# An attention, gated feed-forward and slot-expert chain on one core: the norms directly behind their scores, the transposes three slots behind

## The edit

Two edits in `program_steps`. In the list of a turn, the norms' part moves from behind Q and K to directly behind the scores. In the placing, a PT part has to stand at least three slots behind the latest `before` instead of one, and a norm part no longer moves `before`. The x of tile 4, the first that holds tokens of the second batch, is put one slot ahead of its gate group instead of two. The computation and the sizes of all instructions stay.

```diff
-TURN = """PT PdT | PVd PV0 PV1 pool_V+ | S0+ S1+ Sd+ mx0+ mxd+ mx1+ exd+ ex+ | Q++ | K++ | norm+ norm_d+"""
+TURN = """PT PdT | PVd PV0 PV1 pool_V+ | S0+ S1+ Sd+ mx0+ mxd+ mx1+ exd+ ex+ | norm+ norm_d+ | Q++ | K++"""
...
     for i in range(1, tiles):
 
-        put(place_of[("gate", (i, 0))] - 2 if i < t0 else place_of[("gate", (t0 - 1, 0))] + i - t0, ("xs", i))
+
+        put(place_of[("gate", (i, 0))] - (1 if i == batch_tokens // P else 2) if i < t0
+            else place_of[("gate", (t0 - 1, 0))] + i - t0, ("xs", i))
...
-            if part[0][0] in ("PVd", "norm", "PT0"):
-                n = max(n, before + 1)
+            n = max(n, before + {"PVd": 1, "norm": 1, "PT0": 3}.get(part[0][0], 0))
             free = [m for m in range(n, n + 8) if may_stand(part, m)]
             if units(part):
                 n = min(free, key=lambda m: price(part, m, n))
-            if part[0][0] in ("PT0", "S0", "pool_V", "norm"):
+            if part[0][0] in ("PT0", "S0", "pool_V"):
                 before = n
             after[n] += part
```

## The program it belongs to

```python
# q, k, v: (4, 8, 576, 64) fp32; 4 batches of 8 heads
def _attn_ref(q, k, v):
    factor, scale = 4, 1.0 / np.sqrt(D)
    # pooled: means of 4 neighbouring rows of q, k and v, softmax attention, each row repeated 4 times
    q_d = q.reshape(B, H, Sd, factor, D).mean(axis=3)      # k_d, v_d alike
    out_up = np.repeat(sm_attn(q_d, k_d, v_d), factor, axis=2)
    # local: only keys less than 4 positions away
    mask = np.abs(pos[:, None] - pos[None, :]) < factor
    scores = np.where(mask, scale * np.matmul(q, k.transpose(0, 1, 3, 2)), -1000000000.0)
    attn = np.exp(scores - np.max(scores, axis=-1, keepdims=True))
    attn = attn / (np.sum(attn, axis=-1, keepdims=True) + 1e-09)
    return out_up + np.matmul(attn, v)

# x: (2304, 512), the attention's output; w_gate, w_val: (512, 1536); w_out: (1536, 512)
def _moe_ref(x, w_gate, w_val, w_out):
    gate = 1.0 / (1.0 + np.exp(-(x @ w_gate)))
    return gate * (x @ w_val) @ w_out

# phi: (512, 32); 8 experts of 4 slots each, w1: (8, 512, 1024), w2: (8, 1024, 512)
def _moe2_ref(x, phi, w1, w2):
    logits = x @ phi
    d = softmax of logits over the tokens
    slot_input = d.T @ x
    slot_out[e] = np.maximum(slot_input[e] @ w1[e], 0.0) @ w2[e]      # for each expert e
    c = softmax of logits over the slots
    return c @ slot_out                                               # (2304, 512)
```

## Where the time went without the edit

| | before |
|---|---|
| median of 3 runs | 568.73 us (567.99 to 570.59) |
| the profiled execution | 570.26 us, span 568.5 us |
| mean granted TensorE clock | 0.972 of full speed |
| busy TensorE (PE) | 534.9 us, 94% of the span |
| busy VectorE (DVE) | 225.9 us, 40% |
| busy ScalarE (ACT) | 196.0 us, 34% |
| busy GpSimd (POOL) | 101.8 us, 18% |

### Profiler output for the unedited kernel

How to read it: one execution, slowest core, us unless ns; L and a number is a source line. 1 busy time by engine, 2 the same in 40 slices (tenths; PEclk the granted TensorE clock), 3 DMA queues, 4 the chain that set the end, 5 groups by cost and what they waited for, 6 DMA issues and landing times.

```text
span 568.5 us, 11795 instructions
## 1 busy us (share of the span) xinstructions
PE 534.9 (94%) x4770; PEld 409.2 (72%) x4770; DVE 225.9 (40%) x484; ACT 196.0 (34%) x530; POOL 101.8 (18%) x171
## 2 busy tenths in 40 slices
PE   6897899999999999999999999999999999999983
PEld 5676777887787878778787777777787778864432
DVE  2576675534545444334244525451212221140103
ACT  3765473434334433333251434232233111231012
POOL 7654204231143121112121211200000000000000
PEclk9977799999999999999999999999999999999997
DMA  8866982220132111112110300108003257599948
GB/s 200 217 162 161 231 215 50 59 65 22 45 84 45 46 41 47 40 30 59 45 43 12 75 22 24 26 4 293 1 1 144 79 202 278 218 398 393 402 183 332
DMA packets 86709, 71.00 MB, mean 125 GB/s; under 512 B 61312, under 2 KB 65920, under 8 KB 86656
## 3 DMA queue, kind: packets, MB, share of 16 engines
q1 hardware_dynamic: 86656, 70.25, 40.3%
HBM read 65.52 MB, written 4.72 MB: 124 GB/s over the span
## 4 chain that ended last, share of the span: by engine, by line
PE 85%; DVE 6%; ACT 4%; issue 2%; DMA 1%; SPq 0%; ACTq 0%; DVEq 0%
PE gateb L1018 26%; PE valb L1018 25%; PE unitb L1028 4%; PE unitb L926 3%; PE unitb L919 3%; PE unitb L1118 3%; PE gateb L1137 2%; PE unitb L1042 2%; PE unitb L971 2%; PE unitb L1067 2%; DVE w_hl L821 2%; PE unitb L934 1%; DMA ktok<-in_k_dram 1%; PE unitb L955 1%; DVE outs L1186 1%
## 5 line engine op out<-in xcount | busy, mean ns | idle before, releaser
L1018 PE MATMUL gateb<-w_hl,xhl 128*128 128x512 f32 x648 | 164.0, 402 | 1.1 <-ACT xhl L640 1.1
L1018 PE MATMUL valb<-w_hl,xhl 128*128 128x512 f32 x648 | 162.8, 400 | 0.0
L1018 PEld LDWEIGHTS gateb<-w_hl,xhl 128*128 128x128 f32 x648 | 120.0, 190 | 31.2 <-issue 6.2
L1018 PEld LDWEIGHTS valb<-w_hl,xhl 128*128 128x128 f32 x648 | 118.8, 189 | 25.8 <-issue 1.6
L833 DVE SCALAR_TENSOR_TENSOR hid<-hid,valb 128x512 f32<-128x512 f32 x54 | 37.1, 687 | 136.0 <-PE valb L1018 136.0
L712 ACT ACTIVATE hid<-gateb 128x512 f32<-128x512 f32 x54 | 32.3, 598 | 164.4 <-PE gateb L1018 164.4
L629 POOL TENSOR_TENSOR vd<-v 72x256 f32<-72x256 f32 x16 | 12.6, 787 | 127.2 <-PE unitb L955 107.5
L1028 PE MATMUL unitb<-ident,hid 128*128 128x128 f32 x216 | 32.1, 272 | 0.0
L640 ACT ACTIVATE hT<-unitb 128x512 f32<-128x512 f32 x54 | 31.8, 592 | 0.4 <-PE unitb L1028 0.4
L1028 PEld LDWEIGHTS unitb<-ident,hid 128*128 128x128 f32 x216 | 26.6, 140 | 7.0 <-issue 0.4
L825 DVE TENSOR_TENSOR xhl<-xraw,xhl 128x512 fp32r<-128x512 f32 x18 | 12.9, 719 | 44.4 <-ACT xhl L640 44.4
(11 more groups left out here) (185 smaller groups left out, 657.5 us busy)
## 6 DMA issues: line engine op xcount, KB each, us to landing
ew_low<-in_moe_w_dram SPq DMA_DIRECT2D x19, 1024.0 KB, 11.7
ew_high<-in_moe_w_dram SPq DMA_DIRECT2D x13, 1024.0 KB, 8.0
qtok<-in_q_dram SPq DMA_DIRECT2D x32, 144.0 KB, 2.8
ktok<-in_k_dram SPq DMA_DIRECT2D x32, 144.0 KB, 3.1
v<-in_v_dram SPq DMA_DIRECT2D x32, 144.0 KB
out_dram<-outs SPq DMA_DIRECT2D x18, 256.0 KB, 3.0
vloc<-in_v_dram SPq DMA_DIRECT2D x32, 112.0 KB
xraw<-in_moe_w_out_dram SPq DMA_DIRECT2D x12, 256.0 KB, 4.8
```

The costliest lines, as they stand in the source:

```text
L1018: last = mm(bank[:, :], xhl[:, i % NX, x, kk, :], w_hl[:, c, m, w, kk, :], start=j == 0, stop=j == len(order) - 1)
```

## On the chip

New time over old: 0.9962, so close to no change.

The changed kernel took 567.73 us (median of 12 runs, 565.69 to 572.77). The kernel before took 569.94 us in its 12 runs beside it. The ratio is 0.9962, with a 95% interval of 0.9943 to 0.9980. Timed once more in a later comparison it came out at 0.9977 (0.9947 to 1.0007). Ratios are taken over the fast executions of both kernels, and a difference in us worked out from one can lie some tenths of a us off that of the medians. The profiled execution took 568.50 us with a span of 566.7 us.

The account below looks back on a forecast made before the run. It took TensorE to bound the kernel where the change acts. Somewhat over half of 2.3 us of norm waits gained, at most 0.5 us lost, bank waits unchanged: 568.7 - 1.2 = 567.5 us, between 565.2 and 570.3 us.

Parts of the forecast that it names:

- the bank wait was counted as unchanged: At the pooled transposes: TensorE's 1.7 us wait for ScalarE's eviction of hT may come out shorter or longer, counted as unchanged.
- The feared new bank waits: Strongest opposite way: later transposes pile up, 0.7 us at each of a few pairs, tile 4's x 1 us late; 571.8 us.
- The very pair that the prediction took for one with nothing to gain: Norm's last multiply ended at 269.11 us, transposes began at 269.45 us; so most pairs have nothing to gain.
- the waits for the norms go, worth somewhat over half of 2.3 us: TensorE's four waits for norms, 1.2 us for probd and 1.1 us for prob; likely gain somewhat over half of 2.3 us.
- VectorE idles, so an earlier norm only fills idle time: Mixed stage: VectorE busy 7.61 and 3.74 us in two stretches, so an earlier norm only fills time it would idle.
- later products and the later x of tile 4 cost at most 0.5 us: Transposes and products with v move back, tile 4's x is split one slot ahead of its gate group: at most 0.5 us.

## Afterwards

### Why the prediction was right in its number and only half right in its reason

A slot is one group of 12 gate or val matmuls with the small work listed behind it, and its step is the time to the start of the next group. TR are the transposes of the product hid, hT their result, which ScalarE copies out of PSUM. PT0, PT1, PdT0 and PdT1 are the transposes of a pair's local and pooled probabilities (prob, probd), and a unit is one such piece of work with a PSUM bank of its own. A pair is a pair of heads, its norms are VectorE's scaling of these probabilities by the inverse of their sums, and the split of x makes its high part on ScalarE and then its low part on VectorE.

**The main cause.** The kernel became faster by 2.2 us (ratio 0.9962). The largest gain, 2.1 us in the trace, is that the transposes of the probabilities of pairs 7, 8 and 15 no longer stand in one slot with a TR. With only these places taken over and all norms left where they were, the kernel was 1.8 us faster (0.9968, interval 0.9949 to 0.9988), and its slots 20 to 38 and 70 to 73 were shorter by 0.97 and 1.12 us. Against it stands a loss of 2.6 us in the trace, from one pair whose norms now run too early; its step is told below. The timeline of TensorE around pair 15, before:

```profile
374.85 0.60 PE L1028 MATMUL unitb<-ident,hid 128*128 128x128 f32 x4
375.38 0.64 PE L961 MATMUL unitb<-ident,prob 64*70 64x64 f32 x16
376.75 0.45 PE L944 MATMUL unitb<-ident,probd 48*72 48x48 f32 x12 [0.73 <-ACT hT L640]
377.01 0.25 PE L947 MATMUL unitb<-ident,prob 64*70 64x64 f32 x2
377.19 1.19 PE L1018 MATMUL valb<-w_hl,xhl 128*128 128x512 f32 x4
```

and in the changed kernel:

```profile
374.21 0.60 PE L1029 MATMUL unitb<-ident,hid 128*128 128x128 f32 x4
374.57 3.02 PE L1019 MATMUL valb<-w_hl,xhl 128*128 128x512 f32 x12
377.51 0.64 PE L962 MATMUL unitb<-ident,prob 64*70 64x64 f32 x16
377.99 0.42 PE L945 MATMUL unitb<-ident,probd 48*72 48x48 f32 x12
378.25 0.22 PE L948 MATMUL unitb<-ident,prob 64*70 64x64 f32 x2
```

The units turn over four PSUM banks here. TR and the four transpose units are five, and the last falls on the bank that TR has just filled. ScalarE empties that bank late, behind a tanh and, in this slot, its half of the split of x. Its timeline in the kernel before:

```profile
375.05 0.60 ACT L712 ACTIVATE hid<-gateb 128x512 f32<-128x512 f32 x1 [2.64 <-PE gateb L1018]
375.54 0.62 ACT L640 ACTIVATE xhl<-xraw 128x512 fp32r<-128x512 f32 x1
376.06 0.59 ACT L640 ACTIVATE hT<-unitb 128x512 f32<-128x512 f32 x1
```

The eviction ends at 376.65 us and the pooled transposes begin at 376.75 us. In the changed kernel a slot of 3 us lies between TR and the transposes, the eviction ends within it, at 376.02 us, and the pooled transposes at 377.99 us wait for nothing. The arithmetic from steps: TR with the transposes took 5.07 us, TR alone takes 3.08 us, the transposes alone 3.83 us, an empty slot 2.85 us, so standing together cost 5.07 - (3.08 + 3.83 - 2.85) = 1.01 us. At pair 7, whose slot has no split of x, the same sum gives 4.65 - (3.18 + 3.83 - 2.85) = 0.49 us. Both are some 0.3 us above the waits in the trace (0.73 and 0.21 us), so not all of the cost shows as a wait. In a run that also moved pair 11's transposes out of their TR's slot, these slots became another 0.92 us shorter. The Trainium skill ("Perfetto Trace Analysis", Matmuls) advises to rotate independent groups through banks, so that one group's evacuation overlaps the next group's matmuls. The trace agrees, with a limit in numbers: one unit more than banks, and the overlap ends in a wait of 0.21 to 0.73 us.

**Step: the bank wait was counted as unchanged.** The prediction saw the 1.7 us of waits for ScalarE's eviction of hT, called them bank waits, and left them at their old value in the sum. This failed. There were six such waits, of 2.5 us, three of them booked as "issue"; the three of pairs 7, 8 and 15 went, with 1.2 us, and the steps around them became 2.1 us shorter, the largest gain. The feared new bank waits did not come. The very pair that the prediction took for one with nothing to gain, pair 11 at 269.45 us, had such a wait in the kernel before:

```profile
270.82 0.45 PE L944 MATMUL unitb<-ident,probd 48*72 48x48 f32 x12 [0.73 <-ACT hT L640]
```

It has it in the changed kernel too, since its transposes stayed in their TR's slot. (The multiply that ended at 269.11 us was that of prob alone; that of probd ran to 270.05 us, still ahead of these transposes.) The question to ask was which slots hold five units in four banks, and whether the three-slot rule takes transposes out of them.

**Step: the waits for the norms go, worth somewhat over half of 2.3 us.** It added 1.2 us for probd and 1.1 us for prob in four waits, and these belong to two pairs with opposite fates. Pair 13 gained: its slots 57 to 59 became 1.38 us shorter, and 1.40 us shorter when the norms of pairs 5 to 15 alone were moved ahead in the kernel before, which as a whole became 1.5 us faster (0.9973, interval 0.9951 to 0.9994). In the kernel before the norm stands behind the split of x, and VectorE is held for 4.22 us by ScalarE's half of it:

```profile
323.52 0.69 DVE L825 TENSOR_TENSOR xhl<-xraw,xhl 128x512 fp32r<-128x512 f32 x1 [4.22 <-ACT xhl L640]
324.13 0.80 DVE L788 TENSOR_REDUCE sm<-prob 128x9 f32<-128x630 f32 x1
...
326.38 0.64 PE L961 MATMUL unitb<-ident,prob 64*70 64x64 f32 x16 [0.84 <-DVE prob L794]
```

So it was the wait ahead of the norm, not the norm's own 3 us, that made it late. Pair 4's waits (0.21 and 0.88 us) went too, but a longer one took their place.

**Step: VectorE idles, so an earlier norm only fills idle time.** This failed twice. In slot 4 pair 4's norms now run ahead of the product hid that TR waits for. VectorE comes to them late, since it is still splitting weights until 83.9 us. In the changed kernel:

```profile
83.85 0.80 DVE L789 TENSOR_REDUCE sm<-prob 128x9 f32<-128x630 f32 x1
...
86.77 0.83 DVE L784 TENSOR_TENSOR probd<-probd,invd 128x432 f32<-128x432 f32 x1
87.52 0.68 DVE L834 SCALAR_TENSOR_TENSOR hid<-hid,valb 128x512 f32<-128x512 f32 x1
...
88.34 0.96 PE L1029 MATMUL unitb<-ident,hid 128*128 128x128 f32 x4 [2.15 <-DVE hid L834]
```

Before, hid was multiplied at 85.19 us and the norms followed. The mean share of busy time says nothing here: what counts is which step stands ahead in the engine's queue when TensorE needs the one behind. The Trainium skill ("PSUM — Partial Sum Buffer", Engine vs sequencer instructions) calls VectorE's queue a strict FIFO, and the rows agree, with hid starting at 87.52 us, right behind the norms. The idle 2.15 us then cost more than itself. The granted clock in the busy time by stretch of the changed kernel (stretch, length, busy times of PE, PEld, DVE, ACT and POOL, then the clock):

```profile
85.00:88.00 3.00, 1.20 (x6) 0.66 (x4) 2.90 (x6) 1.11 (x2) 2.84 (x4) 1.00 0.30 65
88.00:91.00 3.00, 2.65 (x35) 2.22 (x36) 1.42 (x3) 1.25 (x3) 0.02 (x1) 0.58 0.00 0
91.00:94.00 3.00, 3.00 (x12) 2.38 (x12) 0.07 (x1) 0.85 (x4) 0.00 (x0) 0.85 0.01 3
```

After the wait the clock falls to its half level of 1.2 GHz for part of the two stretches of 3 us, where the kernel before keeps 1.00. Idle time and clock together make 2.56 us in slots 4 to 19. The wait itself is 1.06 us longer than the two that it replaced (2.15 against 0.21 + 0.88 us), which leaves some 1.5 us for the clock, an estimate by difference. With pair 4's norms alone moved ahead, the kernel before became 3.4 us slower (1.0061, interval 1.0040 to 1.0083). With them alone put back, the changed kernel was 3.1 us faster than before (0.9946, interval 0.9924 to 0.9968). The second failure is pair 12: the same order makes the TR of slot 52 wait, and slots 49 to 52 grow by 0.54 us. With the changed places of the transposes and all norms late they stay within 0.01 us of before. In the changed kernel:

```profile
296.02 0.63 PE L1029 MATMUL unitb<-ident,hid 128*128 128x128 f32 x4 [0.36 <-DVE hid L834]
```

**Step: later products and the later x of tile 4 cost at most 0.5 us.** This held. No gate group waits for x in the mixed stage, and slot 23, which now holds that split, takes 4.94 us like slots 11 and 35 with the same units and without it.

**The sum.** The prediction had -1.2 us, half of the 2.3 us of waits for norms, and nothing in the sum for the cost of up to 0.5 us. The measured difference is -2.2 us. That 567.5 us came so near to the measured 567.73 us is luck: the base of 568.7 us, the median of 3 executions, lies 1.2 us under the 569.94 us of the 12, and the gain was taken 1.0 us too small. Two errors of opposite sign, a bank gain left out and a stall not foreseen, also cancel for the most part; the range of 5 us was wide enough to hold with either of them alone. In the trace, slots 20 to 93 became 3.0 us shorter by places and norms, and slots 4 to 19 2.6 us longer by pair 4, which is -0.44 us together and not yet the measured -2.2 us.

**What stays open.** From slot 4 on the two profiles of the changed kernel are only 0.44 and 0.13 us shorter than that of the kernel before, while the two timed comparisons say 2.2 and 1.3 us. The second interval reaches up to 1.0007. Behind slot 93 all eight profiles on record take 111.2 or 111.3 us to the end of the span. The rest would have to lie ahead of slot 4, whose start varies from 82.14 to 86.12 us over the eight profiles (83.20 and 86.12 us in the two of the changed kernel), or in how much the stall costs in executions other than the profiled ones. The timed runs don't agree on that cost: with pair 4's norms alone moved ahead it is 3.4 us, while the changed kernel stands only 0.9 us behind itself with these norms put back, by ratios of two separate comparisons. No run here separates the two. The stall and its cause are shown; how large a part it has in the 2.2 us is not.

### What to carry to other kernels

When steps are placed in one list for all engines, count the units that share a rotation of PSUM banks between two long groups: the one that comes back to a bank just filled waits for the eviction, and the wait is longer when the evicting engine has another job in that slot. Check a cheap step moved ahead on an idle engine against what stands behind it in the queue and against what may hold it up from ahead, at every place and not in the mean. Exempt the first place if the start of the pipeline is different: here, in the trace, one pair of twelve took back 2.6 of the 3.0 us that the rest had won.

### What the runs showed of the hardware that was not expected

An idle stretch of TensorE of 2.14 or 2.15 us in slot 4 was followed by the half clock in all three profiles that had it. Granted clocks of 0.58 and 0.85 stand in the changed kernel's two stretches of 3 us behind it, and 0.86 and 0.57 in its second profile, while waits of 1.1 to 1.5 us one slot earlier, and 1.09 us in slot 4 itself, had the full clock after them. In the profile of the kernel before with the norms of pairs 5 to 15 moved ahead, a wait of 2.93 us for a bank in slot 3 did the same, with no norm involved: the gate group of 12 matmuls behind it took 5.47 us in place of 3.0 us, at a granted clock of 0.50 and 0.51. The second thing is how exactly the steps repeat. The step sum of slots 20 to 38 was 80.86 or 80.87 us in all five profiles with the changed order (81.84 us before), so a difference of 0.2% of the time can be taken apart slot by slot where the timed runs scatter by 1%.
